# Reordering the start of a one-core attention and feed-forward kernel: two engines' instruction order, and who rounds the weight slices

**Profile.** The page is one execution under the profiler, slowest core; times in us unless marked ns, Lnnn a source line. Parts: engine busy times, 40 slices in busy tenths (PEclk is TensorE's granted clock), DMA queues, the critical chain, the costliest instruction groups (busy, mean ns, idle before and its releaser), DMA issues.

```text
span 891.9 us, 16948 instructions
## 1 busy us (share of the span) xinstructions
PE 871.9 (98%) x6644; PEld 726.6 (81%) x6644; DVE 537.0 (60%) x982; ACT 455.4 (51%) x882; POOL 69.2 (8%) x61
## 2 busy tenths in 40 slices
PE   7899999999999999999999999999999999999997
PEld 4788888888888888888888888888888888888886
DVE  5889976776667676644365655454555554554544
ACT  4877676666666665755677432332332332323232
POOL 3113211111111111100000100000000000000000
PEclk9999999999999999999999999999999999999999
DMA  8722222112122111500222200200200200200001
GB/s 288 254 88 81 101 76 94 50 39 98 54 86 84 66 50 40 191 1 1 89 89 71 72 1 0 71 1 1 71 1 1 72 1 0 71 1 1 36 0 38
DMA packets 23459, 54.22 MB, mean 61 GB/s; under 512 B 2384, under 2 KB 3920, under 8 KB 23376
## 3 DMA queue, kind: packets, MB, share of 16 engines
q1 hardware_dynamic: 23376, 53.09, 17.7%
HBM read 43.65 MB, written 9.44 MB: 60 GB/s over the span
## 4 chain that ended last, share of the span: by engine, by line
PE 90%; DVE 5%; issue 2%; ACT 1%; DMA 1%; POOL 0%; SPq 0%; DVEq 0%; ACTq 0%; POOLq 0%
PE h_ps L657 15%; PE y_ps L657 14%; PE y_ps L658 14%; PE h_ps L658 14%; PE y_ps L659 14%; PE h_ps L659 14%; PE att_ps L816 1%; PE att_ps L824 1%; PE att_ps L787 1%; PE att_ps L802 1%; DVE dec L1219 1%; PE att_ps L729 1%; DMA qkf_sb<-qkf 1%; DVE g_lo L1185 1%; DVE qkf_sb L1228 1%
## 5 line engine op out<-in xcount | busy, mean ns | idle before, releaser
L1185 DVE TENSOR_TENSOR g_lo<-gate,g_hi 128x512 fp32r<-128x512 f32 (+1 forms) x207 | 134.9, 652 | 303.8 <-ACT g_hi L973 303.0
L657 PE MATMUL h_ps<-x_hi,w_hi 128*128 128x512 f32 (+1 forms) x624 | 238.1, 382 | 6.3 <-DVE gate L1133 5.1
L657 PE MATMUL y_ps<-g_hi,w_hi 128*128 128x512 f32 (+1 forms) x627 | 233.4, 372 | 1.0 <-DVE y_sb L1191 1.0
L658 PE MATMUL y_ps<-g_lo,w_hi 128*128 128x512 f32 (+1 forms) x627 | 233.1, 372 | 0.0
L659 PE MATMUL y_ps<-g_hi,w_lo 128*128 128x512 f32 (+1 forms) x627 | 233.0, 372 | 0.0
L658 PE MATMUL h_ps<-x_lo,w_hi 128*128 128x512 f32 (+1 forms) x624 | 232.6, 373 | 0.0
L659 PE MATMUL h_ps<-x_hi,w_lo 128*128 128x512 f32 (+1 forms) x624 | 232.6, 373 | 0.0
L935 ACT ACTIVATE soft<-h_ps 128x512 f32<-128x512 f32 x95 | 56.8, 598 | 262.9 <-PE h_ps L659 261.8
L657 PEld LDWEIGHTS h_ps<-x_hi,w_hi 128*128 128x128 f32 x624 | 117.3, 188 | 30.8 <-issue 6.9
L657 PEld LDWEIGHTS y_ps<-g_hi,w_hi 128*128 128x128 f32 x627 | 118.1, 188 | 22.0 <-DVE y_sb L1191 1.2
L658 PEld LDWEIGHTS y_ps<-g_lo,w_hi 128*128 128x128 f32 x627 | 118.1, 188 | 20.6
(11 more groups left out here) (108 smaller groups left out, 582.5 us busy)
## 6 DMA issues: line engine op xcount, KB each, us to landing
qkf_sb<-qkf SPq DMA_DIRECT2D x24, 512.0 KB, 3.8
w_raw<-w SPq DMA_DIRECT2D x32, 384.0 KB, 5.7
v_sb<-v SPq DMA_DIRECT2D x24, 304.0 KB, 4.6
qkf_sb<-qkf SPq DMA_DIRECT2D x24, 256.0 KB, 4.0
qkf_sb<-x_mid SPq DMA_DIRECT2D x6, 768.0 KB, 5.6
out<-y_sb SPq DMA_DIRECT2D x16, 256.0 KB, 2.3
x_mid<-y_sb SPq DMA_DIRECT2D x15, 256.0 KB, 2.3
x_mid<-y_sb SPq DMA_DIRECT2D x6, 128.0 KB, 1.8
```

The costliest lines, as they stand in the source:

```text
L657: nc.tensor.matmul(out_ap, hi1, hi2, start=start, stop=False, skip_group_check=True)
L658: nc.tensor.matmul(out_ap, hi1, lo2, start=False, stop=False, skip_group_check=True)
L1185: nc.vector.tensor_tensor(g_lo[:, t % 2, g.columns(t)], gate[:, t % 2, 0:g.n], g_hi[:, t % 2, g.columns(t)].bitcast(F32), ALU.subtract).th ...
```

**Starting point.**

| what | before |
|---|---|
| median of 3 runs | 893.64 us |
| the profiled execution's own time | 893.61 us |
| its span in the profile | 891.9 us |
| TensorE matmul busy | 871.9 us (98%) |
| VectorE / ScalarE / GpSimd busy | 537.0 / 455.4 / 69.2 us |
| TensorE granted clock | 0.999 of full speed |
| first matmul of the first group (`h_ps`, L657) starts | 21.11 us |
| one VectorE step over 112x512 (`keys`, L1239) | 0.69 us |
| ScalarE's copy of one slice to `w_hi` (L986) | 0.83 us, 16 in the first 54 us |
| GpSimd's subtraction for one slice (L637) | 1.83 us |
| matmul waiting for VectorE's `gate` (L1133), first 130 us | 5.1 us in 7 waits, the longest 1.6 |
| transfers, first 21 us / 21 to 30 us / 30 to 40 us | 291 / 261 / 332 GB/s |

**Reference program.**

```python
def _attn_ref(q, k, v, f_logit):            # (4, 8, 768, 48) each
    f = 1.0 / (1.0 + np.exp(-f_logit))
    for t in range(S):
        state = f[:, :, t, :, None] * state + np.einsum('bhd,bhe->bhde', k[:, :, t], v[:, :, t])
        y[:, :, t] = np.einsum('bhd,bhde->bhe', q[:, :, t], state)

def _moe_ref(x, w_in, w_out):               # 3072 tokens, 384 -> 2048 -> 384
    h = x @ w_in
    return (np.maximum(h, 0.0) + np.log1p(np.exp(-np.abs(h)))) @ w_out

def _moe2_ref(x, w_in, w_out):              # the same shapes
    h = x @ w_in
    return np.where(h >= 1, h, np.where(h <= -1, 0.0, (h + 1) ** 2 / 4)) @ w_out

# x = _attn_ref(...) as (3072, 384); then _moe_ref, then _moe2_ref
```

**Patch.** VectorE's first steps are put in another order: the scan of unit 1 comes before the keys of unit 0, each Newton step is split in two functions that are placed around the keys, its intermediate goes to `gate` in place of `dec`, and the two small steps per unit (`worst`, `by`) come after the masks. TensorE scores unit 0 before it turns the keys of unit 1, and its eight filling products are placed 6, 1 and 1 in place of 3, 2 and 3. GpSimd takes from ScalarE the high parts of slices 4 to 15: five of them right after its first subtractions, the others one a slot. ScalarE takes from VectorE the "plus one" for units 2 and 3.

```diff
--- before.py
+++ after.py
@@ -36,6 +36,7 @@
 T2 = P // 2
 FIRST = 2
 EARLY = 4
+AHEAD = 9
 CAP = 2.0 ** 40
 RAW = 6
 SLOTS = range(2, FT + 2)
@@ -322,6 +323,7 @@
         y_front = sem("y_front")
         y_front_left = [sem(f"y_front_left{k}") for k in range(KT)]
         whi_done = sem("whi_done")
+        whi_done_pool = sem("whi_done_pool")
         w_done = sem("w_done")
         w_done_pool = sem("w_done_pool")
         worst_done = sem("worst_done")
@@ -456,6 +458,17 @@
         def pool_splits(m):
 
             return m in (0, 1, 2, 2 * FT - 2, 2 * FT - 1)
+
+        def pool_highs(m):
+
+            return EARLY <= m < FT
+
+        def high_split(eng, m):
+
+            if pool_highs(m):
+                eng.wait_ge(whi_done_pool, m + 1 - EARLY)
+            else:
+                eng.wait_ge(whi_done, m + 1 - sum(pool_highs(i) for i in range(m)))
 
         def slice_split(eng, m):
 
@@ -631,20 +644,25 @@
                     pool.wait_ge(inv_done, u + 1)
                     pool.tensor_tensor(q, q, inv[0:ROWS, j], ALU.mult).then_inc(q_done, 1)
 
+            def high_w(m):
+                pool.wait_ge(w_in[m % RAW], 16 * (m // RAW + 1))
+                nc.gpsimd.tensor_copy(w_hi[:, m % FT, :], w_raw[:, m % RAW, :]).then_inc(whi_done_pool, 1)
+
             def split_w(m):
                 if pool_splits(m):
-                    pool.wait_ge(whi_done, m + 1)
+                    high_split(pool, m)
                     nc.gpsimd.tensor_tensor(w_lo[:, m % FT, :], w_raw[:, m % RAW, :], w_hi[:, m % FT, :].bitcast(F32),
                                             ALU.subtract).then_inc(w_done_pool, 1)
 
             pool.wait_ge(q_done, FIRST)
             for m in range(EARLY):
                 split_w(m)
+            for m in range(EARLY, AHEAD):
+                high_w(m)
             for g in LAYER0:
                 for slot in SLOTS:
-                    if g.index == 0:
-                        for m in first_splits(slot):
-                            split_w(m)
+                    if g.index == 0 and AHEAD <= slot + 6 < FT:
+                        high_w(slot + 6)
                     for u, s in prep_at(g, slot):
                         prep(u, s)
             split_w(2 * FT - 2)
@@ -902,12 +920,12 @@
                 up(g, 1)
 
             pe.wait_ge(consts, 8)
-            keep_warm(3)
+            keep_warm(6)
             turn_keys(0)
-            keep_warm(2)
+            keep_warm(1)
+            score_whole(0)
             turn_keys(1)
-            keep_warm(3)
-            score_whole(0)
+            keep_warm(1)
             score_whole(1)
             result_whole(0)
             result_whole(1)
@@ -979,6 +997,8 @@
                     nc.scalar.activation(y_sb[:, k, 0:g.n], y_ps[k][:, 0:g.n], ACT.Copy).then_inc(y_ps_free[k], 1)
 
             def split_w(m):
+                if pool_highs(m):
+                    return
                 act.wait_ge(w_in[m % RAW], 16 * (m // RAW + 1))
                 if m >= FT:
                     lower = [g for g in GROUPS if g.layer == m // FT - 1][-1]
@@ -991,7 +1011,7 @@
                 if s == 0:
                     act.wait_ge(f_in[j], 16 * (u // RING + 1))
                     nc.scalar.activation(f, qkf_sb[0:ROWS, j, 2], ACT.Exp, scale=-1.0).then_inc(e_done, 1)
-                    if u < FIRST:
+                    if u < B:
                         act.wait_ge(e_done, u + 1)
                         nc.scalar.activation(f, f, ACT.Relu, bias=1.0).then_inc(one_e, 1)
                 if s == 2:
@@ -1195,7 +1215,7 @@
                 f = inv[0:ROWS, j]
                 if s == 1:
 
-                    if u >= FIRST:
+                    if u >= B:
                         dve.wait_ge(e_done, u + 1)
                         nc.vector.tensor_scalar(f, f, 1.0, None, ALU.add).then_inc(one_e, 1)
                     dve.wait_ge(one_e, u + 1)
@@ -1230,6 +1250,27 @@
                     if has_future(u):
                         dve.wait_ge(inv_done, u + 1)
                         nc.vector.tensor_copy(by[0:ROWS, batch(u)], f[:, :, P - 1]).then_inc(by_done, 1)
+
+            def newton_first(u):
+                dve.wait_ge(inv0_done, u + 1)
+                nc.vector.scalar_tensor_tensor(out=newton_of(u), in0=dec[0:ROWS, u], scalar=-1.0, in1=inv[0:ROWS, u],
+                                               op0=ALU.mult, op1=ALU.mult).then_inc(newton, 1)
+
+            def refine_first(u):
+                f = inv[0:ROWS, u]
+                dve.wait_ge(newton, u + 1)
+                nc.vector.scalar_tensor_tensor(out=f, in0=newton_of(u), scalar=2.0, in1=f, op0=ALU.add,
+                                               op1=ALU.mult).then_inc(inv_done, 1)
+
+            def newton_of(u):
+                return gate[0:ROWS, u, :].rearrange("p (b t) -> p b t", b=PAIRS)
+
+            def ends_first(u):
+                if u >= 1:
+                    dve.wait_ge(worst_done, u)
+                dve.tensor_tensor(worst[0:ROWS], worst[0:ROWS], dec[0:ROWS, u, :, P - 1], ALU.max).then_inc(worst_done, 1)
+                dve.wait_ge(inv_done, u + 1)
+                nc.vector.tensor_copy(by[0:ROWS, batch(u)], inv[0:ROWS, u, :, P - 1]).then_inc(by_done, 1)
 
             def keys(u):
                 j = u % RING
@@ -1332,7 +1373,7 @@
             def split_w(m):
                 if pool_splits(m):
                     return
-                dve.wait_ge(whi_done, m + 1)
+                high_split(dve, m)
                 nc.vector.tensor_tensor(w_lo[:, m % FT, :], w_raw[:, m % RAW, :], w_hi[:, m % FT, :].bitcast(F32),
                                         ALU.subtract).then_inc(w_done, 1)
 
@@ -1451,18 +1492,20 @@
             dve.wait_ge(consts, 8)
             prep(0, 1)
             prep_end(0, 1)
-            keys(0)
             prep(1, 1)
             prep_end(1, 1)
+            newton_first(0)
+            keys(0)
+            refine_first(0)
+            queries(0)
+            newton_first(1)
             keys(1)
-            prep(0, 3)
-            prep_end(0, 3)
-            queries(0)
-            prep(1, 3)
-            prep_end(1, 3)
+            refine_first(1)
             queries(1)
             main(0, 1)
             main(1, 1)
+            ends_first(0)
+            ends_first(1)
             main(0, 3)
             main(1, 3)
             split_w(3)
```

**Effect.** New time over old: 1.0040, so close to no change.

The changed kernel is slower. Its median is 896.83 us over 6 runs (894.42 to 898.80), against 893.42 us before (892.94 to 893.85, 6 runs): a ratio of 1.0040, with a 95% interval of 1.0029 to 1.0050. A second set of 6 runs gave 896.30 us (894.42 to 898.64), ratio 1.0044 (1.0031 to 1.0057). The prediction was 891.3 us in a range of 889.0 to 893.2.

What follows compares the result with a forecast made beforehand. TensorE has no gap from about 120 us, so only the first stretch can give anything. 1.4 + 1.5 + 0.8 - 1.4 = 2.3 us off 893.64 gives 891.3 us, range 889.0 to 893.2.

Steps and rivals of the forecast that it cites:

- The start: Before the first group: unit 1's scan moved into VectorE's idle time, small steps put off; first group about 1.4 us earlier.
- ScalarE's relief: At slice 2: without ScalarE's three copies its activation starts some 1.5 us earlier, until VectorE's three subtractions (2.68 us) limit it.
- The two additions: From 30 to 40 us, with VectorE nearly full: two additions (0.43 us each) taken off VectorE give about 0.8 us.
- GpSimd's copies, 0.2 us each for seven: Seven later copies on GpSimd slow VectorE's work beside them, 0.2 us each, so 1.4 us are given back.
- The five early copies: Copies right after GpSimd's first subtractions; the sum charged only the seven later copies, so these had no cost.
- The way to the other side: Twelve GpSimd copies each slow full VectorE by 0.42 us, high parts come late: near 895.6 us; slower by over 0.2%: 0.09.

Runs made afterwards that it cites:

- two faster kernels: High parts on ScalarE, small steps late, fillers 5, 1, 0 (891.42 us); plus slice 4 early, slice 7 on GpSimd (890.05). Additions back on VectorE: 891.11 and 889.67 us.
- the kernel with the shortened start: The changed kernel with all high parts on ScalarE, small steps behind slice 3's subtraction, and fillers 5, 1, 0 in place of 6, 1, 1: 891.42 us.

**Why the prediction was wrong.**

The main cause of the slowdown is that GpSimd's copies of the weight slices hold up VectorE. With the copies put back on ScalarE and all else kept, the kernel took 892.71 us instead of 896.3. With them put back and GpSimd casting a constant into an unused tile at the same places, it took 895.0 us, so 2.3 of the 3.6 us come from GpSimd merely running beside VectorE. A part of the 3.6 us goes by way of four tiny VectorE steps before the first group: with these alone moved, the changed kernel took 894.54 us and its runs spread over 1.4 us in place of 4.2.

The prediction added up 1.4 us for the start, 1.5 for ScalarE's relief and 0.8 for two additions, and took off 1.4 for the copies. The runs split this in two. The start and the additions, forecast at 2.2 us, gave 0.6 us by themselves (892.71 us against 893.26 before), which is within the noise. Moving the copies, forecast at a net gain of 0.1 us, cost 3.6 us. That is the larger error, and it turned the sign.

Point by point:

- **The start, 1.4 us.** The mechanism was right: the scan went into idle time, and the scores of unit 1 started at 14.54 us where 14.5 was forecast. The first group started 1.04 us earlier in the profiled run. The size is not fixed: in nine profiles with the same fillers ahead, the twelve filling matmuls ahead of the first turned keys took between 6.90 and 8.11 us, and in the seven of them in which TensorE waited at most 1.6 us for the first group, that group started 0.3 to 1.2 us earlier than in the kernel before. The small steps, called "put off", were put beside GpSimd's running subtractions. There a copy of four columns took 1.83 us, and TensorE waited 1.60 us before the first group where 1.26 is its wait without the hold-up.
- **ScalarE's relief, 1.5 us.** The activation of slice 2 did start earlier by 1.5 us beyond the lead (24.63 us against 27.17, less the 1.04). But `gate` of that slice came behind VectorE's own three subtractions (2.68 us) as before, and the next group matmul that waited started at 28.39 instead of 29.43: the lead of 1.04 us and nothing more. The forecast named this limit and then counted the full term. At that place it was worth 0; what the relief did remove is a wait of 0.60 us of VectorE for the next high part.
- **The two additions, 0.8 us.** In two faster kernels, both with nearly all copies on ScalarE, putting the additions back on VectorE changed the time by 0.3 and 0.4 us for the better, within the spread. ScalarE takes 0.63 us for what takes VectorE 0.42, and its copy of the next slice stands right behind: VectorE waited 1.26 us for it in the first of the two, and 0.59 us with the additions back. In the changed kernel itself, where ScalarE has room, the move was not tested.
- **GpSimd's copies, 0.2 us each for seven.** This is the step that failed. In the profiled run, from 28.4 to 48.5 us, the lead of 1.04 us became a lag of 0.52, although VectorE was spared 0.83 us of additions and 0.60 us of waiting for a high part. That makes 1.04 + 0.52 + 0.83 + 0.60 = 3.0 us for seven copies, 0.43 us each, twice the price. With only these seven on GpSimd the kernel took 896.35 us, 3.6 more than with none. VectorE subtractions that took 1.68 and 2.02 us beside one GpSimd product took 2.46 and 2.78 us with casts behind the product; alone such a subtraction takes 0.94 us. So the price could have been read from the kernel before: one GpSimd product of 1.28 us made a subtraction 0.7 to 1.1 us longer. The forecast took its 0.42 us from the one subtraction that met only the last 0.5 us of GpSimd's work, and halved it.
- **The five early copies, counted as free.** With these alone on GpSimd the kernel took 893.59 us, 0.9 above none, with clocks down to 0.995. In its profile each of the four small steps (0.16 us alone) lasted 0.77 to 0.86 us, TensorE waited 2.63 us before the first group, and its granted clock then was 0.81 and 0.62 over two stretches of 3 us. The forecast had no term for the clock.
- **The way to the other side** was given as 895.6 us: twelve copies at 0.42 us, 5 us, less 3.7 us of gains, and a little waiting. That it came near the measured 896.8 is in part luck. The price per copy fits the 0.43 measured for seven, but not for its reason, since a copy took about 0.9 us and not the 1.83 of a subtraction; all twelve together cost 3.6 us net of ScalarE's relief; and the gains were nowhere near 3.7. It had deserved more than 0.09.

What stays open: the slower runs of the changed kernel itself have no profile. That their clock falls before the first group is inferred from the profiles of two related kernels, the one with only the five early copies and the one with three more fillers (a wait of 2.06 us and then a clock of 0.53), and from the run with the small steps moved. Of the 3.6 us, 1.3 are not explained by GpSimd running beside VectorE alone. Single copies can't be priced by adding: twelve cost less with the small steps moved (894.54 against 893.38 us without copies, 1.2 us) than the seven later ones alone (3.6 us). A part may be that the kernel with the seven keeps VectorE's wait of 1.26 us for ScalarE's copy of slice 7, which the twelve remove; the rest is not settled.

**What to carry to other kernels.**

Work given to GpSimd is not free for VectorE: look in the trace for VectorE operations with two SBUF inputs, or copies, that stretch to the end of a GpSimd instruction, and price the move by that stretch. It can pay for a single copy where VectorE has idle time and waits for exactly that copy: slice 7 alone on GpSimd gave 0.6 us (890.68 to 890.05). With all other copies on ScalarE, two fillers less, the small steps moved, slice 4 earlier and the additions on VectorE, the kernel reached 889.67 us against 893.5. A term of a sum whose next limit is known counts only up to that limit. A tiny step ahead of a stage's first input is worth moving if it can get stuck.

**What the runs showed of the hardware.**

- A VectorE instruction of 112x4 elements took 0.15 to 0.17 us alone and 0.45 to 1.83 us beside GpSimd, while `gate` of 128x256, with one input in PSUM, took 0.41 us with or without.
- It goes both ways: a GpSimd cast of 128x768 took 0.82 us at the shortest and 1.68 us beside VectorE's work, in the same profile.
- The clock of TensorE fell to the lower level for a few us behind waits of 1.8 to 2.6 us in profiles of five kernels (granted clock down to 0.53 to 0.69 in a stretch of 3 us). It did not fall behind a wait of 2.39 us in the kernel with seven late copies, nor behind 2.28 us in the one with casts that nobody reads, nor behind 1.99 us in the second profile of the changed kernel, so the wait's length alone doesn't decide it.
- What a lower mean clock goes with differs by kernel: 897.2 to 898.8 us at clocks of 0.995 to 0.997 in the changed kernel, against 894.42 at 0.999; in the kernel with the shortened start the runs at 0.997 took 891.2 to 891.5 us and those at 1.0 took 891.9 to 892.6. That VectorE sets the pace in the second is the likely reason, not a tested one.
